# Attention's q, k and v in six transfers per step instead of ten, and a later wait for the router weights

## The edit

q is loaded for two steps (four heads) at once, in two transfers per pair of steps, into a buffer twice as wide; k in two transfers that each bring 128 rows of both heads; v in three, one for each block of queries, in place of 2, 4 and 4 per step. ScalarE issues k of the first two steps and v of the first, and then loads its activation table. Six instead of eight weight blocks are split in the startup, each one earlier in the loop by one or two turns. The router's weights and the noise are loaded behind the weights of the first group, and TensorE waits for them at its logits and no longer before the first MLP group.

```diff
--- before.py
+++ after.py
@@ -60,7 +60,7 @@
 PER_GROUP = STEPS // NG
 LEAD = 2
 MB = 2 * FC
-BEGUN = 8
+BEGUN = 6
 
 
 def after(eng, sem, value):
@@ -87,7 +87,7 @@
 def build(nc, q, k, v, w_in, w_out, w_gate, w_noise, noise, w1, w2, out):
     xs_dram = nc.dram_tensor("x_by_expert", (E * CAP, RW), F32, kind="Internal").ap()
 
-    q_v = q.rearrange("b (c two) (g t p) d -> b c two g p t d", two=2, g=GROUPS, p=TP)
+    q_v = q.rearrange("b h (g t p) d -> b g t p h d", g=GROUPS, p=TP)
     k_v = k.rearrange("b (c two) s d -> b c two s d", two=2)
     v_v = v.rearrange("b (c two) s d -> b c two s d", two=2)
     w_in_v = w_in.rearrange("(c p) n -> p c n", p=P)
@@ -184,7 +184,7 @@
         v_win = [row(f"v_win{i}", [P, GB, 2, DH], align=512) for i in range(2)]
         prob = [row(f"prob{i}", [P, GB, P], align=512) for i in range(3)]
         probT = [row(f"probT{i}", [P, GB * P], align=512) for i in range(2)]
-        q_raw = [row(f"q_raw{i}", [TP, 2, P]) for i in range(2)]
+        q_raw = [row(f"q_raw{i}", [TP, 2, 2 * P]) for i in range(2)]
         k_raw = [row(f"k_raw{i}", [P, 2, P]) for i in range(2)]
         mask = row("mask", [P, GB, P])
         mx = row("mx", [P, 2, GB])
@@ -446,29 +446,36 @@
         def x2t_bank(g, t):
             return banks[6 if g == LAST - 1 and t == 1 else 5]
 
+        def by_head(ap):
+            return ap[:].rearrange("p t (h d) -> p t h d", h=2)
+
+        def load_q(eng, duo):
+
+            b, g, c = step_of(2 * duo)
+            after(eng, qk_turned, 2 * duo - 2)
+            for t in range(2):
+                eng.dma_start(q_raw[duo % 2][:, t].rearrange("p (h d) -> p h d", h=4), q_v[b, g, t][:, 2 * c:2 * c + 4]).then_inc(q_loaded[duo % 2], 16)
+
+        def load_k(eng, n):
+            b, g, c = step_of(n)
+            par, start = n % 2, g * AG
+            after(eng, qk_turned, n - 1)
+            for t in range(2):
+                first_row = start - QB + t * P
+                skipped = QB if first_row < 0 else 0
+                eng.dma_start(by_head(k_raw[par])[skipped:P, t], k_v[b, c, :, first_row + skipped:first_row + P].rearrange("h p d -> p h d")).then_inc(k_loaded[par], 16)
+
+        def load_v(eng, n):
+            b, g, c = step_of(n)
+            par, start = n % 2, g * AG
+            after(eng, attended, n - 1)
+            for w in range(GB):
+                first_row = start + (w - 1) * QB
+                skipped = QB if first_row < 0 else 0
+                eng.dma_start(v_win[par][skipped:P, w], v_v[b, c, :, first_row + skipped:first_row + P].rearrange("h p d -> p h d")).then_inc(v_loaded[par], 16)
+
         @block.sync
         def _(sp):
-            def load_qk(n):
-                b, g, c = step_of(n)
-                par, start = n % 2, g * AG
-                after(sp, qk_turned, n - 1)
-                for h in range(2):
-                    sp.dma_start(q_raw[par][:, :, h * DH:(h + 1) * DH], q_v[b, c, h, g]).then_inc(q_loaded[par], 16)
-                for h in range(2):
-                    cols = slice(h * DH, (h + 1) * DH)
-                    back = 0 if g == 0 else QB
-                    sp.dma_start(k_raw[par][QB - back:P, 0, cols], k_v[b, c, h, start - back:start + QB]).then_inc(k_loaded[par], 16)
-                    sp.dma_start(k_raw[par][:, 1, cols], k_v[b, c, h, start + QB:start + AG]).then_inc(k_loaded[par], 16)
-
-            def load_v(n):
-                b, g, c = step_of(n)
-                par, start = n % 2, g * AG
-                after(sp, attended, n - 1)
-                for h in range(2):
-                    sp.dma_start(v_win[par][QB:P, :, h], v_v[b, c, h, start:start + AG].rearrange("(w p) d -> p w d", p=QB)).then_inc(v_loaded[par], 16)
-                    before_it = 1 if g == 0 else 0
-                    sp.dma_start(v_win[par][0:QB, before_it:GB, h], v_v[b, c, h, start - QB + before_it * QB:start + AG - QB].rearrange("(w p) d -> p w d", p=QB)).then_inc(v_loaded[par], 16)
-
             def load_w(j):
                 after(sp, mw_low, j - RAWS + 1)
                 kind, c = weight_block(j)
@@ -477,28 +484,24 @@
                 else:
                     sp.dma_start(raw[j % RAWS][:], w_out_v[:, c]).then_inc(mw_loaded[j % RAWS], 16)
 
-            load_qk(0)
-            load_qk(1)
-            load_v(0)
+            load_q(sp, 0)
+            load_q(sp, 1)
             load_w(0)
             load_w(1)
-            load_qk(2)
-            load_v(1)
+            load_k(sp, 2)
+            load_v(sp, 1)
             load_w(2)
             load_w(3)
             for i in range(PER_GROUP + LEAD):
                 if i < PER_GROUP + 1:
-                    load_qk(i + 3)
+                    if i % 2 == 0:
+                        load_q(sp, i // 2 + 2)
+                    load_k(sp, i + 3)
                 if i >= 3:
-                    load_v(i - 1)
-                if i >= 2:
+                    load_v(sp, i - 1)
+                if 2 <= i < BEGUN + 2:
                     load_w(i + 2)
-            load_v(PER_GROUP + 1)
-            for k in range(DC):
-                rows_k = slice(k * Q, (k + 1) * Q)
-                sp.dma_start(wg[rows_k, :, 0:E], w_gate.rearrange("(k c i) e -> k i c e", k=DC, c=DC)[k]).then_inc(wg_loaded, 16)
-                sp.dma_start(wg[rows_k, :, E:LG], w_noise.rearrange("(k c i) e -> k i c e", k=DC, c=DC)[k]).then_inc(wg_loaded, 16)
-            sp.dma_start(noise_sb[:], noise.rearrange("(t p) e -> p t e", p=P)).then_inc(noise_loaded, 16)
+            load_v(sp, PER_GROUP + 1)
 
             out_v = out.rearrange("(p r) n -> p (r n)", p=P).rearrange("p (g h n) -> g p h n", g=2 * NG, n=ZCOLS)
             pads = xs_dram.rearrange("(e r) c -> e r c", e=E)[:, 0:P].rearrange("e r (h n) -> e r h n", n=RW // 6)
@@ -512,13 +515,21 @@
             for m in range(PER_GROUP, STEPS):
                 g, pair = m // PER_GROUP - 1, m % PER_GROUP
                 if m + 4 < STEPS:
-                    load_qk(m + 4)
+                    load_k(sp, m + 4)
+                if m % 2 and m + 5 < STEPS:
+                    load_q(sp, (m + 5) // 2)
                 if m + 2 < STEPS:
-                    load_v(m + 2)
+                    load_v(sp, m + 2)
                 if g == 0:
                     for j in range(4 * pair + BEGUN + RAWS, 4 * pair + BEGUN + 2 * RAWS):
                         if j < MB:
                             load_w(j)
+                    if pair == PER_GROUP - 1:
+                        for k in range(DC):
+                            rows_k = slice(k * Q, (k + 1) * Q)
+                            sp.dma_start(wg[rows_k, :, 0:E], w_gate.rearrange("(k c i) e -> k i c e", k=DC, c=DC)[k]).then_inc(wg_loaded, 16)
+                            sp.dma_start(wg[rows_k, :, E:LG], w_noise.rearrange("(k c i) e -> k i c e", k=DC, c=DC)[k]).then_inc(wg_loaded, 16)
+                        sp.dma_start(noise_sb[:], noise.rearrange("(t p) e -> p t e", p=P)).then_inc(noise_loaded, 16)
                 else:
                     if m == 2 * PER_GROUP:
                         sp.wait_ge(zeros_set, 1)
@@ -591,8 +602,8 @@
 
             for n in range(PER_GROUP + 1):
                 norm(n)
-                if n >= 1:
-                    low_of_weights(n - 1)
+                if n < BEGUN:
+                    low_of_weights(n)
 
             nc.gpsimd.memset(zeros[:], 0.0).then_inc(zeros_set, 1)
             nc.gpsimd.memset(ones[:], 1.0).then_inc(routing_consts, 1)
@@ -770,6 +781,10 @@
                 act.wait_ge(mw_loaded[j % RAWS], j // RAWS * 16 + 16)
                 nc.scalar.activation(weight_dst(j)[0], raw[j % RAWS][:], ACT.Copy).then_inc(mw_high, 1)
 
+            load_k(act, 0)
+            load_k(act, 1)
+            load_v(act, 0)
+            nc.scalar.preload_act_table_set("exp_and_others")
             act.wait_ge(consts_ready, 8)
             copy_k(0)
             for n in range(PER_GROUP + LEAD):
@@ -781,8 +796,8 @@
                     high_of_o(n - 3)
                 if n < PER_GROUP + 1:
                     exps(n)
-                if n >= LEAD:
-                    high_of_weights(n - 2)
+                if n < BEGUN:
+                    high_of_weights(n)
             high_of_o(PER_GROUP - 1)
             copy_pT(PER_GROUP)
 
@@ -1343,15 +1358,16 @@
         @block.tensor
         def _(pe):
             def turn_qk(n, x2_turns=0):
-                pe.wait_ge(q_loaded[n % 2], n // 2 * 32 + 32)
-                pe.wait_ge(k_loaded[n % 2], n // 2 * 64 + 64)
+                duo = n // 2
+                pe.wait_ge(q_loaded[duo % 2], duo // 2 * 32 + 32)
+                pe.wait_ge(k_loaded[n % 2], n // 2 * 32 + 32)
                 done = n - 1 if n < PER_GROUP + LEAD else n
                 after(pe, k_copied, done)
                 after(pe, q_copied, done)
                 after(pe, x2T_copied, x2_turns)
                 bank = tr_bank(n)
                 for t in range(2):
```

(6 more changed lines are left out.)

## What the kernel has to compute

```
attn:  q, k, v (4, 8, 576, 64) f32
  scores = q @ k^T / sqrt(64), kept where 0 <= i - j < 64, else -1e9
  a = softmax(scores);  x = (a @ v), heads side by side: (2304, 512)
mlp:   h = x @ w_in (512, 2048);  g = h * sigmoid(1.702 h);  x = g @ w_out (2048, 512)
moe:   logits = x @ w_gate;  noise_scale = log1p(exp(x @ w_noise))
  noisy = logits + noise_scale * noise;  top 2 of 8, softmax over the two
  out[token] += weight * (relu(x @ w1[e]) @ w2[e])   for both experts e of the token
```

## Where the time went without the edit

| | |
|---|---|
| time, median of 3 runs | 1083.91 us (1081.68 to 1084.46) |
| profiled execution: time / span | 1081.98 us / 1080.1 us |
| TensorE matmul busy | 995.0 us (92%) |
| VectorE / ScalarE / GpSimd busy | 471.3 / 389.5 / 316.4 us |
| mean granted TensorE clock | 0.968 |
| issues of v, k, q (the larger forms) | 160 of 48 KB, 160 of 32 KB, 96 of 48 KB |
| busy share of TensorE in 40 slices of 27 us | 3539999999999999999998878999999999999995 |
| granted clock in the same slices, tenths | 9759999999999999999999899999999999999998 |

### One profiled run, no edit

How to read it: one execution, slowest core, us unless ns; L and a number is a source line. 1 busy time by engine, 2 the same in 40 slices (tenths; PEclk the granted TensorE clock), 3 DMA queues, 4 the chain that set the end, 5 groups by cost and what they waited for, 6 DMA issues and landing times. The chain is left out here.

```text
span 1080.1 us, 17308 instructions
## 1 busy us (share of the span) xinstructions
PE 995.0 (92%) x5952; PEld 892.2 (83%) x5952; DVE 471.3 (44%) x1190; ACT 389.5 (36%) x957; POOL 316.4 (29%) x343
## 2 busy tenths in 40 slices
PE   3539999999999999999998878999999999999995
PEld 2428888888888898898897867989898989999994
DVE  2414544454355445544335235564535353636220
ACT  2525544344454443444343203332323242414120
POOL 2425630003003002002225231324343443434342
PEclk9759999999999999999999899999999999999998
DMA  3344522224224323112123133544635354545311
GB/s 93 96 96 100 130 76 63 54 61 129 71 79 127 82 50 100 42 31 88 40 69 130 49 125 99 154 144 130 182 105 178 102 174 122 156 133 148 112 51 63
DMA packets 169962, 108.96 MB, mean 101 GB/s; under 512 B 106636, under 2 KB 144524, under 8 KB 169872
## 3 DMA queue, kind: packets, MB, share of 16 engines
q1 hardware_dynamic: 131792, 68.37, 23.2%
q0 software_dynamic: 9280, 28.62, 7.6%
q10 hardware_dynamic: 28800, 10.83, 4.3%
HBM read 82.75 MB, written 27.10 MB: 102 GB/s over the span
## 5 line engine op out<-in xcount | busy, mean ns | idle before, releaser
L1539 PE MATMUL bank<-xe,W 128*128 128x320 f32 (+2 forms) x1536 | 233.6, 314 | 14.8 <-DVE xe L1165 10.8
L1539 PEld LDWEIGHTS bank<-xe,W 128*128 128x128 f32 x1536 | 231.2, 192 | 17.3 <-issue 12.3
L1415 PE MATMUL bank<-xs,W 128*128 128x384 f32 x1152 | 224.9, 343 | 8.5 <-DMA wg<-moe_w_noise 8.5
L1432 PE MATMUL bank<-W,gs 128*128 128x512 f32 x864 | 224.7, 405 | 3.0 <-DVE gs L1047 3.0
L1553 PE MATMUL bank<-W,he 128*128 128x512 f32 x960 | 220.0, 390 | 1.6 <-DVE y_sb L1186 1.6
L1553 PEld LDWEIGHTS bank<-W,he 128*128 128x128 f32 x960 | 179.6, 188 | 39.2 <-DVE y_sb L1186 2.4
L1415 PEld LDWEIGHTS bank<-xs,W 128*128 128x128 f32 x1152 | 199.2, 190 | 10.1 <-DMA wg<-moe_w_noise 8.9
L1432 PEld LDWEIGHTS bank<-W,gs 128*128 128x128 f32 x864 | 156.8, 189 | 36.7 <-DVE gs L1047 3.5
L584 POOL TENSOR_TENSOR prob<-prob,rden 128x384 f32<-128x384 f32 x48 | 39.8, 829 | 355.3 <-DVE rden L1024 355.3
L853 ACT ACTIVATE he<-bank 128x640 fp32r<-128x640 f32 (+2 forms) x72 | 46.2, 645 | 245.6 <-PE bank L1539 242.8
L614 POOL TENSOR_TENSOR W<-raw,W 128x512 fp32r<-128x512 f32 x72 | 93.6, 1303 | 135.4 <-ACT W L816 135.3
(11 more groups left out here) (151 smaller groups left out, 838.3 us busy)
## 6 DMA issues: line engine op xcount, KB each, us to landing
raw<-moe_w SPq DMA_DIRECT2D x128, 256.0 KB, 2.7
xg<-x_by_expert ACTq DMA_DIRECT2D x160, 64.0 KB, 2.5
v_win<-v SPq DMA_DIRECT2D x160, 48.0 KB, 2.2
k_raw<-k SPq DMA_DIRECT2D x160, 32.0 KB, 1.9
q_raw<-q SPq DMA_DIRECT2D x96, 48.0 KB, 1.9
out<-zeros SPq DMA_DIRECT2D x12, 384.0 KB
raw<-moe_w_in SPq DMA_DIRECT2D x16, 256.0 KB, 3.3
raw<-moe_w_out SPq DMA_DIRECT2D x16, 256.0 KB, 3.0
```

The lines of the kernel that those rows point to most:

```text
L1415: ins = nc.tensor.matmul(h_ps[c % 2][:, 0:TG], w_in_s[:, wl, c, d], xs[g % 2][:, xl, d], start=(d == 0 and wl + xl == 0), stop=(d == DC - ...
L1432: ins = nc.tensor.matmul(y_ps[t][:], gs[c % 2][:, gl, t * P:(t + 1) * P], w_out_s[:, wl, c], start=(c == 0 and gl + wl == 0), stop=(c == F ...
L1539: ins = nc.tensor.matmul(hb_ps[u % 2][:, at_b * 512:at_b * 512 + c1 - c0], w1_s[:, wl, f // DC, d, f % DC * P:(f % DC + 1) * P], xe[e % 2] ...
```

## Measured

Run time went down by 3.3%.

| | before | after |
|---|---|---|
| time, median | 1083.80 us (4 runs) | 1047.80 us (4 runs, 1046.92 to 1048.04) |
| ratio after / before | | 0.967, 95% interval 0.9653 to 0.9686 |
| profiled execution: time / span | 1081.98 / 1080.1 us | 1048.04 / 1046.3 us |
| first MLP matmul | 80.81 us | 47.21 us |
| span behind it | 999.3 us | 999.1 us |

The account below looks back on a forecast made before the run. The prediction took SyncE's issue queue to bound the attention stage before the first MLP matmul; 20 us from shorter steps, 8.5 from the router's wait and 2 from the start, partly kept by constants, gave 28 us less: 1056 us, range 1046 to 1068.

Parts of the forecast that it names:

- the initial constants: At the start of the kernel: they keep part of the estimated 2 us from two queues and the early table load.
- Nothing moves behind the first MLP matmul.: From the first MLP matmul on: TensorE is full, so lighter loading can win nothing there.
- The wait for the router's weights goes whole, 8.5 us.: Before the first MLP matmul: this wait of 8.5 us vanishes, since the first logits come a group later.
- A step takes 4.3 us, the queue and the compute chain meet there; the stage ends at 52 us.: Attention startup: queue limit 4.2 us, step without load waits 4.1; stage ends at 52 us against 72.3, 20 us gained.
- the count of twelve lengths: Attention startup: ten steps and a drain last about twelve step lengths, 52 us.
- issues without a pause: Old startup, SyncE's queue: it issues without a pause; eleven issues of 0.60 us make the 6.6 us step.
- The 4.1 us that the forecast took for a step without load waits: Old startup: a step not held by loads took 4.1 us, from 26.20 to 30.29.
- If an issue grows to 0.75 us, 11 us are lost.: Startup queue: if larger transfers lengthen an issue from 0.60 to 0.75 us, a step takes 5.2 us, losing 11 us of gain.
- The two queues at the start and the early table load bring about 2 us.: Start of the kernel: first q and k on two queues and the early table load add an estimated 2 us.
- Two weight blocks fewer are split in time, and the first group starves.: First MLP group: 16 chunks each waiting 2 us would lose 32 us, about 1088 us; held unlikely, slower 0.02.

## Review

### Why the forecast was right in direction and range, and too small in size

The forecast was 1056 us, 28 us less than before, with a range of 1046 to 1068. Measured were 1047.8 us, 36.0 us less: inside the range, near its lower end. The mechanism was the one named, the number of issues on SyncE's queue. The terms of the forecast add up to 30.8 us: 20.3 for the shorter steps, 8.5 for the router's wait, 2 for the start. The forecast took 2.8 off, for the initial constants and for issues that might grow; the issues hardly did. The stage without the router's wait went from 72.3 to 47.2 us, 2.8 us more than the 22.3 forecast for steps and start. The other 2.4 us are the distance between the medians and the traces, which no run explains. The term of the sum that was mis-sized is the length of a step: 4.3 us forecast, 3.85 measured.

**Main cause, shown.** The startup, attention alone ahead of the first MLP matmul, was paced by the number of transfers that SyncE had to issue. With q, k and v cut into ten transfers again (in ScalarE's share of the first loads too) and all else left, the kernel took 1070.83 us in place of 1047.80: 23.0 us of the 36.0 us gained. With 40 transfers of 256 bytes added it took 1062.79 us, though they bring no data to speak of: each held the queue 0.42 us, where one of 64 KB held it 0.47. So the count is what costs, and little of it is bytes. The unnamed waits of the kernel before belong to the same chain: the last k of one step was issued at 46.79 us and landed 1.8 us later, and TensorE turned q and k at 48.67. The DMA engines themselves were not full: busy for 0.39 of the startup before and 0.60 after, with 7.7 and 6.9 MB moved (GB/s times length).

**The clock did not set the old pace.** TensorE's granted clock was 0.50 for the last half of the old startup, and the forecast does not mention it:

```profile
43.00:80.80 37.80, 15.50 (x109) 13.29 (x107) 9.69 (x31) 12.06 (x41) 9.30 (x16) 0.50 0.43 102
33.00:40.00 7.00, 6.15 (x45) 4.81 (x44) 3.88 (x14) 3.19 (x12) 2.46 (x3) 0.51 0.76 190
```

The first row is the kernel before, the second the kernel after; behind the stretch, its length and the busy times of five engines come granted clock, DMA share and GB/s. Before, at 0.50, the turns of q and k stood 6.26 and 6.60 us apart (42.41, 48.67, 55.27 us), no further than the 7.07 us in front of them (from 35.34 us), where the granted clock was 0.88: the queue, which waited next to nothing, set the pace at either clock. In the kernel after, where the chain of copies and softmax sets it, the step from 34.33 to 39.14 us, at 0.51, took 4.81 us, and the one from 25.94 to 29.79, at 1.00, took 3.85.

**"Nothing moves behind the first MLP matmul."** Right: 999.3 us behind it before, 999.1 us after. The first MLP matmul moved from 80.8 to 47.2 us, and that is the gain.

**"The wait for the router's weights goes whole, 8.5 us."** Right. Put back alone it made the kernel 11.1 us slower by the medians and 10.6 by the profiled spans, of which 9.2 are a later start of the MLP. Behind the pause the first twelve MLP matmuls ran at 1.2 GHz, 4.21 us in place of 2.34; the forecast left out this clock. Most of these 1.9 us are given back both there and in the gain as a whole: in the kernel after, TensorE waits 1.3 us for the v of the ninth step right behind its first MLP matmuls, and with the router's wait in place that wait is gone.

**"A step takes 4.3 us, the queue and the compute chain meet there; the stage ends at 52 us."** The term that was mis-sized, in the kernel's favour. The stage ended at 47.2 us. From the first turn of q and k (4.48 us) to the last of the startup (39.14 us) are nine steps, 3.85 us each; the count of twelve lengths was right (47.2 / 3.85 = 12.3). The forecast priced all seven issues of a step at 0.60 us, from one v transfer. In the kernel after the issues take 0.47 (k, v, weights) and 0.49 us (q), and two steps of the queue without a wait (29.72 to 37.00 us) are 7.28 us, so 3.6 us each and not 4.2. The same price had fitted the old step partly by luck: eleven issues of 0.60 us make the 6.6 us seen between two turns, but four of them (k) took 0.43 to 0.45 us and two (q) 0.45, and with the gaps the eleven add up to 6.2 us. The queue is no longer the limit: it waits 11.2 us in this stage, where it had waited 4.6 us in a stage of 81 us ("issues without a pause" is nearly right), and TensorE waits for the scaled probabilities from GpSimd, 10.2 us in seven times. The 4.1 us that the forecast took for a step without load waits was one sample, and lies within what the chain gives (3.85, 4.54 and 4.81 us in three successive steps, the longer ones at the lower clock).

**"If an issue grows to 0.75 us, 11 us are lost."** It did not. k and q grew by 0.04 us each, from 0.43 and 0.45 to 0.47 and 0.49 us, for twice the bytes, and v fell from 0.61 to 0.47. So the part of the 2.8 us that was taken off for this was too careful.

**"The two queues at the start and the early table load bring about 2 us."** Undone alone they cost 4.4 us (1052.16 us), 5.5 us of start of the MLP. The larger effect is not on the first step, which waits for GpSimd's constants until 4.48 us, but on the third turn of q and k, at 9.28 us in place of 11.69 us, since seven issues no longer stand before its load. How the 4.4 us divide between the two queues and the table load was not run. The table load of 1.28 us stands behind ScalarE's seven issues, ends at 6.63 us, and the first copy of k follows at 6.64; without the early load it came right before that copy, which began at 7.99 us.

**"Two weight blocks fewer are split in time, and the first group starves."** It did not happen: up to the end of the kernel after, TensorE's waits name no weight block, and each stretch of 10 us from 60 to 100 us is full. This part of the change was not run alone.

The three parts undone one by one cost 23.0, 11.1 and 4.4 us, 38.5 us together against 36.0 us for the whole, so they overlap by a little. The change in the weight blocks was not undone; the sum leaves it no large part.

The Trainium skill, "DMA: Bandwidth & Descriptors", section "Issuing engines are not separate DMA queues", says that starting transfers from several engines saves only the sequencer's time to initiate them, and that this is usually small next to the transfer. The first half agrees with the small 4.4 us of the start on two queues. The second does not carry over here: an issue of 0.47 us is a fifth of the 2.2 us that v takes to land, but landings overlap (each v is issued about 0.5 us after the last) and issues on one queue do not, and seven to eleven of them make a step.

### What to carry to other kernels

Count the transfers on one queue per step and multiply by the distance between the starts of two issues in the timeline (0.47 to 0.66 us here); where that is the period of the step, and the queue shows next to no waits, merge transfers before touching any engine. In a wait that the profile calls "issue", look at the queue that feeds the buffer: its own list of waits tells whether it is the producer that is late. Put a wait at the first use of the data, and look behind the pause too: slow first matmuls add to its price, and loads that it hid take part of it back.

### What the runs showed of the hardware

- A transfer's hold on SyncE's queue hardly depends on its bytes (medians of single issues, from the 22nd us on but for the 256 bytes): 0.42 us for 256 bytes, 0.43 us for 32 KB and 0.47 us for 64 KB of k, 0.49 us for 96 KB of q. v in its old form, 48 KB from up to three blocks of rows, took 0.61 us; in the new form, 64 KB of one block of rows, 0.47 us.
- The hold of an issue went with what was issued just before it. A weight block of 256 KB took 0.60 us behind a v of the old form, in both kernels that have it, and 0.47 us behind one of the new form; behind another weight block it took 0.43 us. The router's weights, 4 KB, took 0.60 us behind an old v and 0.43 us behind one another. So a part of what the old v cost may show in the row behind it; this was not taken apart.
- A pause of 8.5 us before the first MLP matmul left TensorE at 1.2 GHz for the next twelve, 4.21 us in place of 2.34 us, and showed as a granted clock of 0.54 from 50 to 60 us.
- A granted clock of 1.00 was no proof of full speed. In the first 22 us of the kernel after it stood at 1.00, while the six matmuls of the scores took 1.49 us, as long as at a granted 0.51 (36.88 us), and 0.83 us from 24.68 us on. The lengths of like rows tell more.
